# Block-diagonal k^T v, one outcome product a chunk for both heads, and one more idle product in front of units 3 to 7

### Which function is being tuned?

```python
# q, k, v: (8 batches, 8 heads, 576 positions, 64)
kv = np.einsum('bhsd,bhse->bhde', k, v)          # 64 x 64 for each head
out = np.einsum('bhsd,bhde->bhse', q, kv)
rms = np.sqrt(np.mean(out * out, axis=-1, keepdims=True) + 1e-06)
attn = out / rms * g_norm
x = attn.transpose(0, 2, 1, 3).reshape(4608, 512)
x = ((sigmoid(x @ w_gate) * (x @ w_val)) @ w_out)     # 512 -> 1536 -> 512
g = x @ w2_gate
x = ((g * sigmoid(g)) * (x @ w2_val)) @ w2_out        # 512 -> 1536 -> 512
```

### Which lines change?

The k^T v of a unit is held as a 128 x 128 tile with the two heads' 64 x 64 on the diagonal and zeros beside them. VectorE zeros the tiles once (one 128 x 256 at the start, one 128 x 128 in the second window), ScalarE fills the two diagonal blocks with two copies of 64 x 64 in place of one of 128 x 64, and TensorE makes the outcome with one product of 128 rows and 128 columns a chunk, 6 a unit in place of 12 of 64 rows and 64 columns. The outcome then lies in order of chunk and head, and the copies, squares, sums and scales read it so. In front of units 3, 4, 5, 6 and 7 TensorE makes one idle product more.

```diff
--- before.py
+++ after.py
@@ -148,7 +148,7 @@
         k_early = [att(SP_, 2 * CH * D) for _ in range(SETS)]
         v_early = [att(SP_, 2 * CH * D) for _ in range(SETS)]
         q_early = [att(SP_, 2 * CH * D) for _ in range(2)][::-1]
-        kv_early = [att_o[:, i * D:(i + 1) * D] for i in range(2)]
+        kv_early = [att_o[:, i * P:(i + 1) * P] for i in range(2)]
         spot[0] = 17 * HN
         sq_xn = [att(SP_, 2 * CH * D)]
         xT_early = [att(P, S)]
@@ -178,7 +178,7 @@
         k_late, v_late, q_late = (att_late(SP_, 2 * CH * D) for _ in range(3))
         qT_late = att_late(P, S)
         xT_late = att_late(P, S)
-        kv_late = att_late(P, D)
+        kv_late = att_late(P, P)
         o_late = [sg.rearrange("p i n -> p (i n)")[0:SP_], att_o[0:SP_]]
 
         def k_in(u):
@@ -251,6 +251,7 @@
         q_loaded = [sem(f"q_loaded{i}") for i in range(2)]
         kv_made = sem("kv_made")
         kv_copied = sem("kv_copied")
+        kv_zero = sem("kv_zero")
         qT_made = sem("qT_made")
         qT_copied = sem("qT_copied")
         o_made = sem("o_made")
@@ -389,7 +390,7 @@
         OUT_PIECES = 2 * ROWS
 
 
-        FILLERS = {0: 4, 1: 4, 2: 4, 3: 2, 4: 1, 5: 1, 7: 1}
+        FILLERS = {0: 4, 1: 4, 2: 4, 3: 3, 4: 2, 5: 2, 6: 1, 7: 2}
         FILL = 256
         filler = xs.rearrange("p a n -> p (a n)")[:, 0:FILL]
 
@@ -700,13 +701,11 @@
                 mm.then_inc(qT_made, 1)
 
             def unit_o(u):
-                pe.wait_ge(kv_copied, u + 1)
+                pe.wait_ge(kv_copied, 2 * (u + 1))
                 pe.wait_ge(qT_copied, u + 1)
                 for c in range(CH):
-                    for h in range(2):
-                        hd = slice(h * D, (h + 1) * D)
-                        mm = pe.matmul(ps[0:SP_, att_bank(u) + h, c * D:(c + 1) * D], qT(u)[hd, c * SP_:(c + 1) * SP_],
-                                       kv_sb(u)[hd, :], start=True, stop=True)
+                    mm = pe.matmul(ps[0:SP_, att_bank(u) + c // HALF, c % HALF * P:(c % HALF + 1) * P],
+                                   qT(u)[:, c * SP_:(c + 1) * SP_], kv_sb(u), start=True, stop=True)
                 mm.then_inc(o_made, 1)
 
             def unit_xT(u):
@@ -898,7 +897,14 @@
                 act.wait_ge(qT_made, u + 1)
                 if u >= 2 and u != EARLY:
                     act.wait_ge(o_made, last_use)
-                nc.scalar.activation(kv_sb(u), ps[:, b + 1, HALF * SP_:HALF * SP_ + D], ACT.Copy).then_inc(kv_copied, 1)
+                if u < 2:
+                    act.wait_ge(kv_zero, 1)
+                elif u == EARLY:
+                    act.wait_ge(kv_zero, 2)
+                for h in range(2):
+                    hd = slice(h * D, (h + 1) * D)
+                    nc.scalar.activation(kv_sb(u)[hd, hd], ps[hd, b + 1, HALF * SP_:HALF * SP_ + D], ACT.Copy
+                                         ).then_inc(kv_copied, 1)
                 nc.scalar.activation(qT(u).rearrange("p (b n) -> p b n", b=2), ps[:, b:b + 2, 0:HALF * SP_],
                                      ACT.Copy).then_inc(qT_copied, 1)
 
@@ -909,15 +915,14 @@
 
                     if u not in (EARLY, EARLY + 1):
                         act.wait_ge(xT_made, u - 1)
-                    nc.scalar.activation(xn(u).rearrange("p (c h d) -> p h c d", c=CH, h=2),
-                                         ps[0:SP_, b:b + 2, 0:CH * D].rearrange("p h (c d) -> p h c d", d=D),
+                    nc.scalar.activation(xn(u).rearrange("p (b x) -> p b x", b=2), ps[0:SP_, b:b + 2, 0:HALF * P],
                                          ACT.Copy).then_inc(o_taken, 1)
-                    dst = ps[0:SP_, b:b + 2, 0:CH * D]
+                    dst = ps[0:SP_, b:b + 2, 0:HALF * P]
                 else:
                     if u >= 2:
                         act.wait_ge(xT_made, u - 1)
-                    dst = sq_xn[u % 2].rearrange("p (h x) -> p h x", h=2)
-                nc.scalar.activation(dst, ps[0:SP_, b:b + 2, 0:CH * D], ACT.Square).then_inc(squared, 1)
+                    dst = sq_xn[u % 2].rearrange("p (b x) -> p b x", b=2)
+                nc.scalar.activation(dst, ps[0:SP_, b:b + 2, 0:HALF * P], ACT.Square).then_inc(squared, 1)
 
             def unit_xT(u):
                 b = att_bank(u)
@@ -1237,10 +1242,10 @@
                 if u >= 2:
                     dve.wait_ge(rrms_ready, u - 1)
                 if u < SHARED:
-                    src = sq_xn[u % 2].rearrange("p (h c d) -> p h c d", h=2, d=D)
+                    src = sq_xn[u % 2].rearrange("p (b g d) -> p b g d", b=2, d=D)
                 else:
-                    src = ps[0:SP_, b:b + 2, 0:CH * D].rearrange("p h (c d) -> p h c d", d=D)
-                nc.vector.tensor_reduce(ssum[:, u % 2].rearrange("p (h c) -> p h c", h=2), src, AX.X, ALU.add
+                    src = ps[0:SP_, b:b + 2, 0:HALF * P].rearrange("p b (g d) -> p b g d", d=D)
+                nc.vector.tensor_reduce(ssum[:, u % 2].rearrange("p (b g) -> p b g", b=2), src, AX.X, ALU.add
                                         ).then_inc(summed_sq, 1)
                 dve.wait_ge(summed_sq, u + 1)
                 nc.vector.tensor_scalar(msq[:, u % 2], ssum[:, u % 2], 1.0 / D, EPS, ALU.mult, ALU.add
@@ -1249,11 +1254,11 @@
             def unit_scale(u):
                 b = att_bank(u)
                 dve.wait_ge(rrms_ready, u + 1)
-                r = rrms[:, u % 2].rearrange("p (h c d) -> p h c d", h=2, d=1).to_broadcast([SP_, 2, CH, D])
-                dst = xn(u).rearrange("p (c h d) -> p h c d", c=CH, h=2)
+                r = rrms[:, u % 2].rearrange("p (b g d) -> p b g d", b=2, d=1).to_broadcast([SP_, 2, CH, D])
+                dst = xn(u).rearrange("p (b g d) -> p b g d", b=2, d=D)
                 if u < SHARED:
                     dve.wait_ge(summed_sq, u + 1)
-                    src = ps[0:SP_, b:b + 2, 0:CH * D].rearrange("p h (c d) -> p h c d", d=D)
+                    src = ps[0:SP_, b:b + 2, 0:HALF * P].rearrange("p b (g d) -> p b g d", d=D)
                 else:
                     dve.wait_ge(o_taken, u - SHARED + 1)
                     src = dst
@@ -1284,6 +1289,7 @@
 
             nc.vector.memset(filler, 1.0).then_inc(filler_ready, 1)
             nc.vector.memset(mhalf[:], -0.5).then_inc(mhalf_ready, 1)
+            nc.vector.memset(att_o[:, 0:2 * P], 0.0).then_inc(kv_zero, 1)
             unit_norm(0)
             unit_norm(1)
             unit_scale(0)
@@ -1423,6 +1429,8 @@
                         split_w(4, SUMMED)
                         split_w(5, RAW)
                         split_w(5, SUMMED)
+                        dve.wait_ge(w_lo, n_w(5, SUMMED))
+                        nc.vector.memset(kv_late, 0.0).then_inc(kv_zero, 1)
                         total(11, 0)
                         hidden_s2(0)
                         hop_split(5, 0)
```

### Where does the old version spend its time?

One profiled execution on the slowest core, in us unless ns is written; L12 is line 12 of the kernel. 1 busy time (PEld: TensorE's weight loads), 2 busy tenths in 40 slices (PEclk: granted clock), 3 DMA queues, 4 the chain that ended last, 5 costly groups with the idle time before them and its releaser, 6 DMA issues.

```text
span 1732.0 us, 32020 instructions
## 1 busy us (share of the span) xinstructions
PE 1710.3 (99%) x11794; PEld 1681.0 (97%) x11794; DVE 1190.9 (69%) x1934; ACT 872.7 (50%) x1675; POOL 381.3 (22%) x326
## 2 busy tenths in 40 slices
PE   8899999999999999999999999999999999999998
PEld 7899999999999999999999999999999999999998
DVE  4876677787666678666679877787755557755555
ACT  5666666555444445444456555555443445444443
POOL 5722222013111125111135000013111134211111
PEclk9999999999999999999999999999999999999999
DMA  9787887586555566555565555566555565755652
GB/s 238 250 264 209 274 253 216 215 291 238 200 201 199 193 218 254 194 194 204 198 203 205 187 199 201 201 227 219 215 197 201 201 226 204 243 195 186 199 194 70
DMA packets 217115, 367.00 MB, mean 212 GB/s; under 512 B 50048, under 2 KB 181632, under 8 KB 216960
## 3 DMA queue, kind: packets, MB, share of 16 engines
q1 hardware_dynamic: 216528, 364.56, 63.2%
q10 hardware_dynamic: 432, 0.39, 0.1%
HBM read 234.36 MB, written 130.55 MB: 211 GB/s over the span
## 4 chain that ended last, share of the span: by engine, by line
PE 90%; issue 3%; DVE 2%; DMA 2%; POOL 1%; SPq 1%; ACT 1%; POOLq 0%; DVEq 0%; ACTq 0%
PE ps L829 70%; PE ps L817 15%; PE ps L708 2%; PE ps L693 1%; DMA wops<-in_v_dram 1%; PE ps L698 1%; PE ps L720 1%; POOL rrms L1580 1%; DVE arena L1370 0%; DVE xo L1231 0%; DVE wa L1226 0%; SPq L520 0%; DMA wops<-in_moe_w_out_dram 0%; SPq L417 0%; DMA arena<-x 0%
## 5 line engine op out<-in xcount | busy, mean ns | idle before, releaser
L829 PE MATMUL ps<-xo,wa 128*128 128x384 f32 x6048 | 1068.6, 335 | 3.2 <-DVE arena L1370 2.0
L829 PEld LDWEIGHTS ps<-xo,wa 128*128 128x128 f32 x6048 | 1046.0, 188 | 6.9 <-DVE arena L1370 3.4
L1022 ACT ACTIVATE arena<-ps 128x384 f32<-128x384 f32 (+2 forms) x648 | 316.8, 490 | 593.7 <-PE ps L829 525.0
L1370 DVE TENSOR_TENSOR arena<-ps,arena 128x384 f32<-128x384 f32 (+2 forms) x648 | 351.1, 553 | 362.4 <-PE ps L829 262.6
L1644 POOL TENSOR_TENSOR arena<-arena 128x384 f32<-128x384 f32 (+2 forms) x144 | 153.4, 1090 | 715.2 <-DVE arena L1370 715.2
L1320 DVE TENSOR_TENSOR hop<-arena,hop 128x384 fp32r<-128x384 f32 (+1 forms) x396 | 266.8, 696 | 36.8 <-ACT hop L1004 32.4
L817 PE MATMUL ps<-wb,hop 128*128 128x256 f32 x2268 | 275.6, 283 | 0.8 <-issue 0.7
L817 PEld LDWEIGHTS ps<-wb,hop 128*128 128x128 f32 x2268 | 274.4, 192 | 1.4 <-issue 1.4
L829 PE MATMUL ps<-hop,wb 128*128 128x384 f32 x1512 | 272.2, 336 | 0.2
L829 PEld LDWEIGHTS ps<-hop,wb 128*128 128x128 f32 x1512 | 260.9, 188 | 2.9 <-issue 1.0
L1004 ACT ACTIVATE hop<-arena 128x384 fp32r<-128x384 f32 (+1 forms) x396 | 233.3, 608 | 57.7 <-DVE arena L1388 35.4
(11 more groups left out here) (69 smaller groups left out, 800.7 us busy)
## 6 DMA issues: line engine op xcount, KB each, us to landing
xo<-x_operands SPq DMA_DIRECT2D x168, 768.0 KB, 6.1
x_operands<-xo SPq DMA_DIRECT2D x84, 768.0 KB, 5.3
x<-arena SPq DMA_DIRECT2D x120, 384.0 KB, 3.0
arena<-x SPq DMA_DIRECT2D x96, 384.0 KB, 4.5
xraw<-x SPq DMA_DIRECT2D x22, 768.0 KB, 6.3
wops<-in_moe_w_gate_dram SPq DMA_DIRECT2D x24, 256.0 KB, 5.0
wops<-in_moe_w_val_dram SPq DMA_DIRECT2D x24, 256.0 KB, 4.4
wops<-in_moe_w_out_dram SPq DMA_DIRECT2D x48, 128.0 KB, 2.2
```

Source lines behind the costliest of these rows:

```text
L829: mm = pe.matmul(dst, lhsT, rhs, start=(pr in (1, 5, 2) and c == 0 and i == 0), stop=(c == 1 and i == 2), skip_group_check=(pr in (6, 7, 4 ...
L1022: nc.scalar.activation(dst, bank_part(X_BANK, qq, w, side), ACT.Copy).then_inc(copied, 1)
L1370: nc.vector.tensor_tensor(dst, acc, buf, ALU.add).then_inc(summed, 1)
```

### How fast was the old version?

| what | before |
|---|---|
| median of 3 runs | 1741.04 us |
| the three runs | 1731.08, 1741.04, 1742.28 us |
| span of the profiled execution | 1732.0 us |
| mean granted TensorE clock (share of full speed) | 0.999 |
| TensorE busy | 1710.3 us, 99% |
| VectorE busy | 1190.9 us, 69% |
| ScalarE busy | 872.7 us, 50% |
| GpSimd busy | 381.3 us, 22% |
| chain that ended last: MLP products (L829, L817) | 70% and 15% |
| chain that ended last: outcome products (L708) | 2% |

### Faster or slower?

The kernel needs nearly the same time, 0.26% more.

| | before | after |
|---|---|---|
| first measurement (3 runs of before) | 1741.04 us | |
| both kernels together, 12 runs each | 1733.45 us (1731.08 to 1742.28) | 1738.62 us (1736.09 to 1740.77) |
| span of the profiled execution | 1732.0 us | 1739.0 us |
| mean granted TensorE clock, profiled execution | 0.999 | 0.998 |

The ratio is 1.0026, 95% interval 1.0017 to 1.0036: slower by 4.5 us (the two medians of the table are 5.2 us apart). Executions of after spread by 4.7 us and those of before by 11.2 us, and the profiled execution of after is its slowest (1740.77 us), so a single pair of traces (7 us apart) overstates the change; a second trace of each kernel is used beside the first.

What follows compares the result with a forecast made beforehand. The prediction took TensorE to bound the kernel where most of the change acts, with copies and norms setting the end only in the first 60 us. It added 3.4 + 1.3 + 0.6 = 5.3 us to 1741 us: 1745 us, range 1733 to 1754.

Steps and rivals of the forecast that it cites:

- The sum of 5.3 us slower: Whole kernel: 3.4 us outcome products, 1.3 us idle products and 0.6 us copies, 0.3% slower.
- The largest term, 3.4 us for the outcome products: Outcome products between MLP steps: half as many, each twice the columns, plus 0.15 us a unit for 23 units.
- Three idle products on the chain: In front of units 5, 6 and 7, in TensorE's unbroken stretch from 26.8 to 41.8 us: plus 1.3 us.
- those of units 3 and 4: Added idle products in an earlier wait for GpSimd's power, which ended at 25.8 us: cost nothing.
- The second copy: ScalarE's copy of k^T v, 0.24 us, becomes two: plus 0.6 us in all, hidden elsewhere.
- the two that were counted: Places where the copy lies on the chain: the start, and ahead of the first outcome among MLP products; 0.6 us together.
- The rival: Later copies and norms idle TensorE, clock halves, 26.8 to 41.8 us takes 15 us more: 1761 us; over 1% slower: 0.05.

Runs made afterwards that it cites:

- the block-diagonal part alone: The changed kernel with the idle products put back as in the kernel before; 1736.04 us beside 1733.26 us, ratio 1.0013 (1.0004 to 1.0022).
- the copies alone: The kernel before with only ScalarE's copy of k^T v made as two of 64 x 64; 1734.59 us beside 1733.20 us, ratio 1.0010 (1.0001 to 1.0019).

### Why was the prediction wrong?

The main cause of the measured 4.5 us (1.0026) is the second ScalarE copy of k^T v, which holds up the copy of q behind it. The change with the idle products as before cost 1.0013 (1.0004 to 1.0022), 2.3 us. With one copy in place of two it gave 0.9996 (0.9984 to 1.0008) in a form that leaves the heads unseparated, and 1.0003 (0.9994 to 1.0012) in one that keeps them apart. The added idle products alone gave 1.0008 (0.9999 to 1.0017), 1.4 us, which is not quite clear of noise. The outcome product that gives the change its name holds TensorE no longer than before.

Point by point:
- The forecast of 1745 us: it was 1738.62 us, 6.4 us less. This step failed first: the sum was set on 1741.04 us, the median of three runs, and twelve runs gave 1733.45 us. The lowest of the three, 1731.08 us, was near the kernel's usual time and the two at 1741 and 1742 us were rare ones (later sets of 21 to 34 runs had medians of 1733.2 to 1733.6 us). Read against 1733.45 us, 1745 us would be a rise of 11.5 us, 2.6 times the measured one.
- The sum of 5.3 us slower, hidden mostly in the spread between runs: the direction held, and the size is close (4.5 us, interval 2.9 to 6.2), but by luck. The largest term, 3.4 us for the outcome products, was not there, and terms that were too small or missing (the copies, the drift described below) made up for it. Twelve runs of each did separate the kernels.
- The wide outcome costs 0.15 us more of TensorE a unit, 3.4 us for 23 units: this is the term that failed. The pace of 128 columns was a little overrated (0.102 us a record, not 0.11), and above all the piece was cut at the outcome's own start. The MLP step ahead of it became 0.10 us shorter, since the change to products of 64 rows had cost a gap there. Both steps together went from 3.42 to 3.39 us.
- What stood in its place: the last outcome record ends 0.13 us later, as the old form paid part of its time in gaps and not in records. Squares, sums and then a product of VectorE that an MLP step waits for follow it, and the stretch in which units are woven into the MLPs (unit 13 to 31) grew by 1.2 to 1.8 us in the traces. 0.5 to 0.7 us of that stand at the units with such waits; the rest is at the two units that wait for v. With the outcome's signal alone given 0.37 us later, on the kernel before, the stretch grew by 2.8 us. This is shown as a mechanism; its share in the time was too small to measure in the wide form.
- Three idle products on the chain cost 1.3 us, those of units 3 and 4 nothing: right as far as measured, 1.4 us (1.0008, 0.9999 to 1.0017) for all and 1.0004 (0.9995 to 1.0013) for the two.
- The second copy takes 0.24 us, 0.6 us in all, and hides elsewhere: too small. Made alone on the kernel before, the second copy gave 1.0010 (1.0001 to 1.0019), 1.7 us, of which a lower granted clock (0.9970 beside 0.9981) may be a part; in the wide form two copies took 1.0013 and one 0.9996 and 1.0003. The price is not the copy's duration but the delay of the copy behind it, 0.37 us more (0.49 against 0.12 us), and it is met at more places than the two that were counted: unit 5's outcome waited 0.47 us for ScalarE with two copies, and 0.16 us or not at all with one. Nor do the rows give 0.6 us: the copies that they show on the chain took 0.24 and 0.11 us.
- The rival, that the granted clock falls as TensorE idles longer: it didn't, 0.998 in both. Without the idle products that were there before, it did, for 34 us in the traced execution, and the kernel cost 0.0029 more.

Open: why the transfers of v for units 16 and 28 land later in most kernels with the wide outcome (waits of 1.4 to 3.7 us together, against 0.4 to 0.7 us without it). They are issued only about 0.2 us later after the unit before. These two units hold over half of the woven stretch's growth in the traces where it was 1.2 to 1.8 us.

### What carries over to other kernels?

Price a change of a product's shape over the step ahead and the step behind as well, from start to start: what a form saves or costs can lie in the gaps at its edges, and when its last record ends matters apart from how long it holds TensorE. An extra small copy on an engine's list is priced by how late the next operation starts, and zeroed space in PSUM beside the two blocks, so that one copy fetches both, brought the kernel back to within noise of before here (1.0003). Take the base from more than three runs when the effect is a few tenths of a per cent, and add idle products only where the granted clock shows that one is lacking.

### What did the runs show of the hardware?

- Products of 64 rows that alternate between the two halves of the array ran at 0.048 us a record of 64 columns, the same size over all 128 rows at 0.083 us, and 128 columns over all rows at 0.102 us. Halving the columns of a full-height product saved only a fifth of its time, and the kernel with each split in two took 24 us more than before (1.0138).
- Going from MLP products to 64-row products left a gap of 0.25 us in the weight loads, going to 128-row products none.
- A ScalarE copy of 128 x 64 (0.22 us) let the next copy start 0.12 us behind its own start. Two of 64 x 64 (0.22 us each) ran one behind the other without overlap, and the next copy started 0.49 us behind the first's start.
- A stretch of half clock of 3.4 us turned up in single executions of several kernels (at 273 us in the first trace of after, at 20 us with the idle products alone, at 12 us with the block-diagonal part alone, at 64 us with the copies alone), with no cause found; at half the pace it is worth 1.7 us at most (an estimate). Without the idle products in front of units 3 to 7 it was 34 us.
